# Attention outputs: the order in which the chunks of keys are summed, 0, 1, 3, 4, 2 in place of 0, 1, 2, 3, 4

## What was changed

The chunks of an output are summed in the order 0, 1, 3, 4, 2. The mark that closes the sum in the second bank moves to chunk 2, and the signal `o_ps`, which is on the last matmul, is then on one of 320 columns in place of 64. Start and end marks of the first bank stay.

```diff
-                for c in range(CHUNKS):
+                for c in (0, 1, 3, 4, 2):
 
                     z = (0, 0, 0, P, 2 * P)[c]
                     for x, (pa, pz) in enumerate(((pah, pzh), (pal, pzl))):
...
                         mm = nc.tensor.matmul(ov[:, 512 + z:512 + ZW], left, pz[:, h, c, z:ZW],
-                                              start=(c == 0 and x == 0), stop=(c == CHUNKS - 1 and x == 1),
+                                              start=(c == 0 and x == 0), stop=(c == 2 and x == 1),
                                               skip_group_check=True)
                 mm.then_inc(o_ps, 1)
```

## What the kernel has to compute

```python
scores = np.where(mask, (q @ k.T) / sqrt(D), -1e9)     # mask: block_i >= block_j, block 64
attn = np.exp(scores - max); attn = attn / (sum + 1e-9)
x = attn @ v                                           # 2304 tokens x 512
x = sigmoid(x @ w_gate) * (x @ w_val) @ w_out
out = sum over e of p[:, e] * (relu(x @ w1[e]) @ w2[e])
```

## Baseline

| | before |
|---|---|
| time, median of 3 | 1387.37 us |
| the profiled execution, its own time | 1388.82 us |
| span of that execution in the profile | 1387.0 us |
| TensorE matmul busy | 1362.8 us (98%) |
| TensorE weight load busy | 1253.3 us (90%) |
| VectorE busy | 868.2 us (63%) |
| ScalarE busy | 707.7 us (51%) |
| GpSimd busy | 420.9 us (30%) |
| granted TensorE clock | 0.999 |
| share of TensorE in the chain that ended last | 95% |
| of it the outputs, L505 and L502 | 3% and 1% |
| outputs: first and last matmul of L505 start at | 32.1 and 229.6 us |

### Profiler output for the unedited kernel

How to read it: one execution, slowest core, us unless ns; L and a number is a source line. 1 busy time by engine, 2 the same in 40 slices (tenths; PEclk the granted TensorE clock), 3 DMA queues, 4 the chain that set the end, 5 groups by cost and what they waited for, 6 DMA issues and landing times.

```text
span 1387.0 us, 21384 instructions
## 1 busy us (share of the span) xinstructions
PE 1362.8 (98%) x7736; PEld 1253.3 (90%) x7736; DVE 868.2 (63%) x1375; ACT 707.7 (51%) x1378; POOL 420.9 (30%) x582
## 2 busy tenths in 40 slices
PE   7999999999999999999999999999999999999999
PEld 5888879999989898999999898989899999989897
DVE  6999985774636363758855553737688546455362
ACT  5999995653524252636634442425466444344241
POOL 3787874441122021215410221202144202122100
PEclk9999999999999999999999999999999999999999
DMA  4548632232253131322231542212222213121202
GB/s 99 139 130 184 168 87 65 77 91 77 65 127 94 51 91 31 107 77 76 82 100 33 128 101 76 71 52 91 77 76 84 85 31 107 46 80 57 92 9 83
DMA packets 190217, 117.84 MB, mean 85 GB/s; under 512 B 63872, under 2 KB 168352, under 8 KB 190112
## 3 DMA queue, kind: packets, MB, share of 16 engines
q1 hardware_dynamic: 187120, 111.41, 27.9%
q0 software_dynamic: 1792, 4.76, 2.1%
q10 hardware_dynamic: 1200, 0.30, 0.1%
HBM read 102.27 MB, written 14.16 MB: 84 GB/s over the span
## 4 chain that ended last, share of the span: by engine, by line
PE 95%; DVE 2%; ACT 1%; issue 1%; POOL 0%; DMA 0%; SPq 0%; DVEq 0%; ACTq 0%; POOLq 0%
PE pb L1062 28%; PE pb L1064 28%; PE pb L1063 28%; PE pt L479 3%; PE ov L505 3%; PE st L450 3%; PE ov L502 1%; PE st L465 1%; DVE pzl L382 1%; PE ov L521 1%; ACT pzh L302 1%; ACT probs L286 0%; DVE nmax L364 0%; DMA qn<-in_q_dram 0%; ACT gate L915 0%
## 5 line engine op out<-in xcount | busy, mean ns | idle before, releaser
L1062 PE MATMUL pb<-xch,ul 128*128 128x384 f32 x1176 | 397.7, 338 | 2.1 <-ACT u2b L895 1.2
L1064 PE MATMUL pb<-xch,uh 128*128 128x384 f32 x1176 | 393.4, 335 | 0.0
L1063 PE MATMUL pb<-xcl,uh 128*128 128x384 f32 x1176 | 393.2, 334 | 0.0
L842 POOL TENSOR_TENSOR us<-ura 128x256 f32<-128x256 f32 x84 | 62.6, 745 | 845.9 <-DVE ul L775 830.0
L1062 PEld LDWEIGHTS pb<-xch,ul 128*128 128x128 f32 x1176 | 220.7, 188 | 15.8 <-issue 8.7
L1064 PE MATMUL pb<-ch,rh 128*128 128x512 f32 x576 | 224.6, 390 | 0.0
L1063 PE MATMUL pb<-cl,rh 128*128 128x512 f32 x576 | 224.5, 390 | 0.0
L1062 PE MATMUL pb<-ch,rl 128*128 128x512 f32 x576 | 224.0, 389 | 0.0
L1063 PEld LDWEIGHTS pb<-xcl,uh 128*128 128x128 f32 x1176 | 220.9, 188 | 0.4
L1064 PEld LDWEIGHTS pb<-xch,uh 128*128 128x128 f32 x1176 | 220.7, 188 | 0.0
L954 DVE TENSOR_TENSOR cl<-craw,ch 128x512 fp32r<-128x512 f32 x132 | 92.6, 715 | 107.2 <-ACT ch L889 106.8
(11 more groups left out here) (126 smaller groups left out, 2306.5 us busy)
## 6 DMA issues: line engine op xcount, KB each, us to landing
ura<-in_moe_w_dram SPq DMA_DIRECT2D x96, 256.0 KB, 3.1
craw<-in_moe_w_dram SPq DMA_DIRECT2D x96, 256.0 KB, 2.7
ura<-in_moe_w_gate_dram SPq DMA_DIRECT2D x36, 256.0 KB, 3.3
x1d<-halves SPq DMA_DIRECT2D x32, 288.0 KB, 2.6
ura<-in_moe_w_val_dram SPq DMA_DIRECT2D x36, 256.0 KB, 3.3
craw<-in_moe_w_out_dram SPq DMA_DIRECT2D x36, 256.0 KB, 2.8
out_dram<-mixed SPq DMA_DIRECT2D x18, 256.0 KB, 2.1
qn<-in_q_dram SPq DMA_DIRECT2D x32, 128.0 KB, 2.6
```

The costliest lines, as they stand in the source:

```text
L842: nc.gpsimd.tensor_tensor(us[:, 0, :], a21, a22, ALU.add).then_inc(us_ok, 1)
L1062: nc.tensor.matmul(acc, lhs[1], rhs[0], start=start, stop=False, skip_group_check=True)
L1063: nc.tensor.matmul(acc, lhs[0], rhs[1], start=False, stop=False, skip_group_check=True)
L1064: return nc.tensor.matmul(acc, lhs[0], rhs[0], start=False, stop=stop, skip_group_check=True)
```

## Measured

New time over old: 1.0015, so close to no change.

The kernel with the changed order takes 1389.47 us (median of 20 runs, 1388.71 to 1390.39) against 1387.18 us before (median of 20, 1386.66 to 1388.11): 2.29 us more, a ratio of 1.0015 with a 95% interval of 1.0009 to 1.0022.

A forecast was written before the change was run, and what follows sets the result against it. TensorE was taken to bound the attention part (95% of the chain of waits); 0.11 us less 0.03 gave 0.08 us per output, over some 29 outputs 2.4 us, with a forecast of 1389.6 us, between 1386.0 and 1391.0.

The forecast's parts named there:

- a turn to the scores that waits for the matmul in front of it: Output's end: the scores' first load waits for the last matmul, losing 0.12 us; 320 columns delay it about 0.11 us more.
- the sum itself: Whole attention part: 0.08 us for each output, over some 29 outputs that scores follow, 2.4 us slower.
- The sum for one output: Each output's end: about 0.11 us of longer last stream, less 0.03 us given back by earlier loads, 0.08 us.
- the order inside the output neither adds nor removes load time: Inside an output: with the 320 pair behind the 64 pair, one step's gain is paid back at the end.
- The way to the other side: Turn to scores: 0.12 us is a fixed wait-issuing delay covered by 320 columns; about 0.036 us off each output, 1386.3 us.
- some 29 outputs count: Attention part: some 29 of the 32 outputs are followed by scores and pay 0.08 us each.
- ScalarE's copy of the output would not matter: Output's end: ScalarE's copy waits for the same end as the scores, but seldom holds TensorE; no size given.

## Looking back

### Why the prediction was right

It forecast 1389.6 us, between 1386.0 and 1391.0, and the time is 1389.47 us. The mechanism that it named, a turn to the scores that waits for the matmul in front of it, is what the runs show. That the total fits to 0.13 us is luck: the sum itself, 2.3 to 2.4 us on the 1387.37 us known then, gives 1389.7 to 1389.8, and it was no finer than that.

The main cause: in this kernel a weight load for 64 of the 128 rows, behind matmuls over 128 rows, starts only after the matmul in front of it is through, while a load for 128 rows runs beside that matmul. With 320 columns last, the first load of the scores, for 64 rows, came 0.38 us behind the output's last load in place of 0.23 with 64 columns last; with the same order and the same waits, but the scores over all 128 rows, it came after 0.15 us. The longer turn, less what the earlier last load gives back, is 0.08 us at each of 28 outputs, 2.25 us by the trace and 2.29 us by the times.

- The sum for one output was 0.11 us of longer stream at the end, less 0.03 us that the earlier loads give back. Both terms came out some 0.04 us larger. The turn is 0.15 us longer, and the last load starts 0.06 to 0.07 us earlier in the output (about 1.60 us after the first load in place of 1.66 to 1.69), since no load inside the output waits behind the pair of 320 columns. The end costs more than the longer stream, for the last matmul now stands behind another of 320 columns: it starts 0.15 us after its own load (33.03 and 33.18) in place of 0.03 (33.63 and 33.66). The prediction had argued that the order inside the output neither adds nor removes load time, for what one step gains the end pays back; that balance held, so the two errors in size cancel, and its 0.08 us is what was measured.
- That the turn waits for the matmul before it: this was read from one comparison, 0.23 us in front of the scores (64 rows) and 0.11 us in front of the dense layers (128 rows), and on that alone the semaphore waits in front of the scores could have made it. They did not: with the scores over all 128 rows, behind the same waits, the turn fell to 0.15 us. Met waits put behind a matmul of 320 columns inside each output left the next load at 0.14 us; and the turn took 0.23, 0.29 and 0.38 us with 64, 192 and 320 columns last.
- The way to the other side was a fixed delay from the waits, which 320 columns would cover, with 1386.3 us. A fixed delay would have left at most 0.23 us behind any last matmul, and it fell with the 0.38 us.
- That some 29 outputs count: it is 28. Of the four that the dense layers follow, one stands in front of a wait for ScalarE (0.4 to 0.5 us of idle time) and takes 2.25 us in both traces; the other three gain 0.03 to 0.04 us each, which the prediction left out.
- That ScalarE's copy of the output would not matter: it now waits 16 times for the output's end, 5.7 us in all in place of 3.1, and no engine waits for it in turn.

The Trainium skill, page "TensorEngine Tiling (Array Packing)", section "Tiling Modes", says that changing the tiling mode, and not merely the tile, drains TensorE. The traces agree for the turn from 128 rows to 64: with 320 columns last, the last matmul starts at 33.18, such a matmul holds the next load for a step of 0.14 us, and the load of the scores starts at 33.42, so about 0.10 us after the last columns are through (an estimate from these times); and where the rows stay 128, the load comes 0.11 to 0.15 us after the one before it, without such a delay.

### What to carry to other kernels

Where TensorE turns from matmuls over all 128 rows to matmuls over 64, the matmul in front of the turn is paid in full, so the shortest one belongs there; a long one inside the run has the next load beside it. Other parts of the rows were not tried. Before a long matmul is put last to cover a wait, look in the trace whether the next load starts beside it at all; here the dense layers' load, for 128 rows, did, and the scores' load, for 64, did not. And an effect of 0.08 us, repeated 28 times, is read far better from the starts of loads inside the trace than from whole times that scatter by 1 us.

### What the runs showed of the hardware

Semaphore waits that are already met added nothing to TensorE's loads at the places tried: two of them inside each of 32 outputs left the step of the load behind them, beside a matmul of 320 columns, at 0.14 us, and with the changed order the dense layers' first load, also behind waits, came with the last matmul of the output (both at 231.16). Where the profile names a reason for an idle stretch, it need not be the reason: of the 28 turns of the changed kernel, each 0.38 to 0.39 us from load to load, it put 15 down to "issue" (2.8 us) and 13 to a wait for ScalarE (2.5 us), and with the scores over all 128 rows, behind the same waits, both were gone.

The number of rows is not all that keeps a load from running beside a matmul. In the kernel before, inside the scores, the small bf16 matmul that adds the mask follows the fp32 matmuls, over 64 rows like them and with no semaphore wait between:

```profile
115.14 0.40 PE L450 MATMUL st<-ktl,qth 64*128 64x512 f32 x2
115.15 0.19 PEld L450 LDWEIGHTS st<-kth,qth 64*128 64x128 f32 x2
115.38 0.40 PE L450 MATMUL st<-kth,qth 64*128 64x512 f32 x2
115.61 0.10 PEld L454 LDWEIGHTS st<-ones,maskrow 64*128 64x128 bf16 x2 [0.28 <-issue]
```

The fp32 load at 115.15 runs beside the matmul at 115.14. The bf16 load comes only 0.23 us after the matmul at 115.38 started, about the 0.24 us that lie between the two matmuls of 512 columns, so with their end. Such stretches are 6.1 us in 28 waits of the kernel before; no run here changed the type by itself, so the cause is not shown. The turn back from 64 rows to 128 was not tried by itself either.
